# Delta-rule heads: the solved matrix leaves PSUM unweighted through ScalarE, and GpSimd puts the weights on the right-hand side

**Profiler page.** The page is one execution under the profiler, slowest core; times in us unless marked ns, Lnnn a source line. Parts: engine busy times, 40 slices in busy tenths (PEclk is TensorE's granted clock), DMA queues, the critical chain, the costliest instruction groups (busy, mean ns, idle before and its releaser), DMA issues.

```text
span 1107.0 us, 29061 instructions
## 1 busy us (share of the span) xinstructions
PE 1042.2 (94%) x12592; PEld 930.2 (84%) x12592; DVE 620.9 (56%) x1144; ACT 406.6 (37%) x680; POOL 385.3 (35%) x322
## 2 busy tenths in 40 slices
PE   5799999999899999999999999999969999999996
PEld 5688888888788788888888888887959998999995
DVE  7899999999855525426235245253524455444521
ACT  4456655555644422222213213222322333323310
POOL 7334434432321321421422422324333444344521
PEclk9799999999989999999999999999979999999998
DMA  7133333333325103000100000000043552345100
GB/s 200 52 83 83 90 83 88 92 95 93 108 70 157 54 13 143 22 8 29 29 29 8 22 29 1 1 29 1 22 174 115 164 160 88 95 139 165 53 16 27
DMA packets 41831, 81.12 MB, mean 73 GB/s; under 512 B 9455, under 2 KB 29695, under 8 KB 41688
## 3 DMA queue, kind: packets, MB, share of 16 engines
q1 hardware_dynamic: 36840, 68.62, 20.8%
q0 software_dynamic: 4864, 10.65, 3.4%
HBM read 65.07 MB, written 15.58 MB: 73 GB/s over the span
## 4 chain that ended last, share of the span: by engine, by line
PE 77%; DVE 14%; issue 4%; DMA 2%; ACT 1%; POOL 1%; SPq 1%; DVEq 0%; POOLq 0%
PE gps L1113 12%; PE vps L1113 12%; PE ops L1210 12%; PE vps L1220 12%; PE ops L1129 11%; DVE V L349 3%; PE gps L449 3%; DVE KQ L337 2%; PE ops L525 2%; PE ops L1150 2%; PE vps L435 2%; DVE T L354 2%; PE vps L439 2%; PE ops L435 1%; PE ops L499 1%
## 5 line engine op out<-in xcount | busy, mean ns | idle before, releaser
L819 POOL TENSOR_TENSOR hl<-hf,hh 128x512 fp32r<-128x512 f32 x62 | 81.0, 1306 | 267.7 <-ACT hh L897 267.7
L1113 PE MATMUL gps<-XT,WG 128*128 128x512 f32 x648 | 162.7, 396 | 1.6 <-POOL XT L808 1.6
L1113 PE MATMUL vps<-XT,WG 128*128 128x512 f32 x648 | 159.0, 390 | 0.2 <-DVE xt L946 0.2
L1113 PEld LDWEIGHTS vps<-XT,WG 128*128 128x128 f32 x648 | 121.6, 188 | 25.7 <-DVE hf L1039 0.6
L1113 PEld LDWEIGHTS gps<-XT,WG 128*128 128x128 f32 x648 | 119.6, 188 | 24.8 <-POOL XT L808 1.7
L1035 DVE TENSOR_TENSOR gs<-gps,sig 128x512 f32<-128x512 f32 x72 | 49.7, 691 | 149.6 <-ACT sig L890 149.6
L258 ACT ACTIVATE Tt<-vps 128x512 f16<-128x512 f32 x120 | 71.4, 596 | 124.6 <-PE vps L435 121.6
L1094 DVE SCALAR_TENSOR_TENSOR h2l<-vps,h2h 128x480 fp32r<-128x480 f32 x64 | 42.0, 657 | 111.6 <-ACT h2h L929 111.6
L1129 PE MATMUL ops<-WO,hh 128*128 128x400 f32 x480 | 97.9, 346 | 2.7 <-POOL hl L819 2.7
L1129 PEld LDWEIGHTS ops<-WO,hh 128*128 128x128 f32 x480 | 87.9, 188 | 8.5 <-POOL hl L819 4.0
L929 ACT ACTIVATE h2h<-vps 128x480 fp32r<-128x480 f32 x64 | 36.4, 569 | 155.3 <-PE vps L1220 155.3
(11 more groups left out here) (178 smaller groups left out, 2041.8 us busy)
## 6 DMA issues: line engine op xcount, KB each, us to landing
raw<-in_w_experts SPq DMA_DIRECT2D x32, 768.0 KB, 6.0
kvraw<-in_k SPq DMA_DIRECT2D x24, 192.0 KB, 2.4
kvraw<-in_v SPq DMA_DIRECT2D x24, 192.0 KB, 2.4
x<-Y SPq DMA_DIRECT2D x48, 96.0 KB, 2.3
xr<-x SPq DMA_DIRECT2D x24, 192.0 KB, 2.4
KQ<-in_k_feat SPq DMA_DIRECT2D x22, 192.0 KB, 3.0
KQ<-in_q_feat SPq DMA_DIRECT2D x22, 192.0 KB, 3.4
x<-yo SPq DMA_DIRECT2D x5, 768.0 KB, 3.5
```

The source lines that it names most:

```text
L819: pool.tensor_tensor(low(n), hf[:, f % 2], high(n), ALU.subtract).then_inc(hl_done, 1)
L1113: mm = pe.matmul(out, WG[:, f // 4, 2 * lo + which, k*512+(f%4)*128:k*512+(f%4+1)*128], X[:, par, k], start=(k == 0 and i == 0), stop=(k = ...
```

**Old kernel.**

- time, median of 3 runs: 1117.38 us (1113.5 to 1120.48)
- the profiled execution's own time: 1108.77 us
- its span: 1107.0 us
- busy over the span: PE 94%, PEld 84%, DVE 56%, ACT 37%, POOL 35%
- busy from 60 to 328 us (heads): PE 248.94, DVE 245.31, ACT 152.37, POOL 97.70 of 268.00 us
- granted TensorE clock in that stretch: 0.99

**Reference program.**

```python
def _attn_ref(q, k, v, beta):                      # 4 x 8 heads, 768 tokens, head_dim 48
    k_n = k / (norm(k) + 1e-06)
    for t in range(S):
        y[:, :, t] = einsum('bhd,bhde->bhe', q[:, :, t], state)
        v_old = einsum('bhde,bhd->bhe', state, kt)
        state = state + bt * einsum('bhd,bhe->bhde', kt, vt - v_old)
...
x = y as 3072 tokens x 384
x = moe(x)     # RMS norm, then (silu(x @ w_gate) * (x @ w_val)) @ w_out, width 1536
return moe2(x) # 8 experts, each token to its best one, width 1024
```

**Change tried.** ScalarE's new `solution` copies the solved matrix from PSUM to `T1` without weights, for both halves at the head of its iteration. VectorE's `scaled` goes. GpSimd's new `weigh` multiplies the right-hand side `R` by the weights in place, and TensorE's `chain_u` waits for that in place of `rhs`. In GpSimd's iteration the scaling of the values (`values`), which stood last and worked two chunks ahead, now follows `weigh` and works one chunk ahead. In the last chunk ScalarE's copies stand behind two parts of the token work.

```diff
@@ gpsimd
+        def weigh(m, b, h):
+            if h == 0: pool.wait_ge(lo_done[1], min(NCH, m + 2) * 2)
+            pool.wait_ge(r_done[h], m + 1)
+            pool.tensor_tensor(R[h][:], R[h][:], coef[:, b, units(h)].unsqueeze(2).to_broadcast([128, HP, D]), ALU.mult).then_inc(rs_done, 1)
...
         def body(n, b, rnd, par):
+            if not I(n, 1):
+                for h in range(2): weigh(n - 1, (b - 1) % NBUF, h)
+                if left(n, 1): values(n + 1, *at(b, rnd, 1))
             if left(n, 2): square(n + 2, *at(b, rnd, 2))
             if left(n, 1):
                 for h in range(2): low(n + 1, 1 - par, h)
             if left(n, 2):
                 scales(n + 2, at(b, rnd, 2)[0])
-                values(n + 2, *at(b, rnd, 2))
         iterations(pool, body)
-        pool.wait_ge(lo_done[1], NCH * 2)
+        for h in range(2): weigh(NCH - 1, (NCH - 1) % NBUF, h)
@@ scalar
+        def solution(m, h):
+            act.wait_ge(c_mm[h], m + 1)
+            act.wait_ge(u_mm[h], m)
+            act.activation(T1[h][:], pa[h], ACT.Copy).then_inc(t1_done[h], 1)
...
             chain = not I(n, 1); more = left(n, 1)
+            for h in range(2):
+                if chain: solution(m, h)
             for h in range(2): tt_copy(n, 0, h)
...
         next(late)
         next(late)
+        for h in range(2): solution(NCH - 1, h)
         for h in range(2): u_copy(NCH - 1, (NCH - 1) % NBUF, h)
@@ vector
-        def scaled(n, b, h):
-            dve.wait_ge(c_mm[h], n + 1)
-            dve.wait_ge(u_mm[h], n)
-            dve.tensor_tensor(T1[h][:], pa[h], coef[:, b, units(h)].unsqueeze(2).to_broadcast([128, HP, C]), ALU.mult).then_inc(t1_done[h], 1)
...
                     rhs(m, bm, h)
-                    scaled(m, bm, h)
                 grow(n, 0, h)
...
             rhs(NCH - 1, (NCH - 1) % NBUF, h)
-            scaled(NCH - 1, (NCH - 1) % NBUF, h)
@@ tensor, chain_u
             pe.wait_ge(t1_done[h], m + 1)
-            pe.wait_ge(r_done[h], m + 1)
+            pe.wait_ge(rs_done, 2 * m + h + 1)
```

More of the change, by code:

```diff
@@ L100, in attention @@
     e_mm = sem2("e_mm"); e_cp = sem2("e_cp"); c_mm = sem2("c_mm"); t1_done = sem2("t1_done")
-    ks_mm = sem2("ks_mm"); r_done = sem2("r_done"); u_mm = sem2("u_mm"); u_cp = sem2("u_cp"); s_mm = sem2("s_mm"); s_done = sem2("s_done"); y_mm = sem2("y_mm");
+    ks_mm = sem2("ks_mm"); r_done = sem2("r_done"); rs_done = sem("rs_done"); u_mm = sem2("u_mm"); u_cp = sem2("u_cp"); s_mm = sem2("s_mm"); s_done = sem2("s_done"); y_mm = sem2("y_mm");
     y_out = sem2("y_out")
```

**After the run.** New time over old: 1.0075, so slower.

The change makes the kernel slower: 1124.13 us median (1118.06 to 1130.39, 20 runs) against 1116.65 us (1108.03 to 1127.6, 20 runs). The ratio is 1.0075 with a 95% interval of 1.0052 to 1.0099, so about 8.4 us (0.0075 x 1116.65), 5.8 to 11.1.

The account below looks back on a forecast made before the run. VectorE and TensorE, both nearly full in the heads, were taken to bound the iteration by turns. 5 us gained (0.45 us in each of 11 iterations) less about 1 us lost at the heads' end gave 1113 us, range 1104 to 1119.

Parts of the forecast that it names:

- VectorE is relieved of 1.37 us an iteration: In each iteration of the heads, two VectorE instructions of 0.685 us go, 1.37 us an iteration.
- GpSimd's and ScalarE's new work hides there: In each iteration, two ScalarE copies of about 0.59 us and two GpSimd products of about 0.8 us should hide.
- 0.45 us an iteration, 5 us in all, is gained: Over the heads' 11 iterations, 0.45 us gained in each, 5 us together.
- The 0.45 us come from the second half: In each iteration, the second half's removed copy shifts grow, matrix, turn and the next grow forward by about 0.6 us.
- the first half's copy is mostly followed by an `rhs` that waits for TensorE anyway: In each iteration, the rhs after the first half's scaled mostly waits for TensorE's chain_ks anyway; no size given.
- Not all of the 1.37 us comes back: In each iteration, 0.45 us counted of the 1.37 us, as VectorE and TensorE bound it by turns.
- At the end of the heads about 1 us is lost: At the last chunk, ScalarE's copies follow token copies ending at 328.7 us, delaying chain_u; about 1 us lost.
- It would end slower, near 1124 us, if GpSimd's products came late in each iteration: In each iteration, late GpSimd products hold chain_u by 0.5 us or more, giving near 1124 us; no separate chance stated.

**Why the prediction was wrong.**

The main cause: the last chunk's weights on GpSimd stand ahead of 6.79 us of token work in GpSimd's queue that used to run in an idle stretch, and TensorE waits 11.15 us for what follows. With the change made in the last chunk alone the kernel took 1126.72 us against 1114.78, a ratio of 1.0098 (1.0063 to 1.0133). With the change everywhere but in the last chunk it took 1111.36 us, 0.9970 (0.9939 to 1.0001). With the whole change, but the two weight subtractions taken ahead of the last weights, it took 1118.55 us, 1.0027 (0.9993 to 1.0061).

The prediction was 1113 us, in a range of 1104 to 1119, as 5 us gained in the iterations less 1 us lost at the end of the heads; 1124.13 us was measured. The ratio says 8.4 us lost. Point by point:

- **VectorE is relieved of 1.37 us an iteration, and GpSimd's and ScalarE's new work hides there.** Right. In an iteration of the kernel after, GpSimd's products (0.829 us each) ended at 223.33 and 224.72 us, while the chain products that need them began at 226.40 and 227.81, about 3 us later each. ScalarE's copies took 0.596 us, in a stretch where it was idle.
- **0.45 us an iteration, 5 us in all, is gained.** Right for an undisturbed iteration: the shortest took 23.83 and 23.84 us in the two kernels with the old iterations (the kernel before, and the one with the change in the last chunk alone), and 23.38 to 23.42 us in the four with the new ones. The sum over all iterations is not settled. With this part alone the kernel was 3.3 us faster (6.8 us faster to 0.1 us slower). The other iterations are longer, up to 27.75 us, and vary from trace to trace for reasons that are not shown, so that nine of them together took 219.90 and 222.36 us with the old iterations and 218.34 to 222.68 us with the new.
- **The 0.45 us come from the second half; the first half's copy is mostly followed by an `rhs` that waits for TensorE anyway.** Wrong, so it is partly luck that 0.45 came out so close. Before the change 5 of 22 `rhs` waited for TensorE, 1.7 us in all; after it 17 did. In an undisturbed iteration the first half's copy gave 0.21 us (first to second `rhs` 1.46 instead of 1.67 us) and the second's 0.25 us (second `rhs` to `matrix` 1.41 instead of 1.66 us), where next to nothing and nearly the whole gain were expected.
- **Not all of the 1.37 us comes back, since VectorE and TensorE bound the iteration by turns.** Right. From 76 to 292 us TensorE's waits for VectorE's `grow` fell from 10.3 to 7.5 us, and VectorE's waits for TensorE rose at `matrix` from 2.6 to 7.1 us and at `rhs` from 1.1 to 5.1 us.
- **At the end of the heads about 1 us is lost, since the last ScalarE copies stand behind token copies that end at 328.7 us.** This is the step that failed. The order of ScalarE's queue was seen, but the token copies were taken to end when they did before. They depend, by way of VectorE, on GpSimd's token subtractions, and the prediction does not mention GpSimd's own queue at the last chunk: `weigh` waits there for `rhs`, and all token work behind it waits too. The first gate product started 16.48 us after the last chunk's `rhs` instead of 5.31, so 11.2 us were lost where 1 us was counted. To the second gate product it is 12.15 us, which less the 3.3 us gained in the iterations gives 8.9, beside the 8.4 that the ratio says.
- **How the loss divides.** Measured to the second gate product it is 12.15 us (23.91 instead of 11.76). With the weight subtractions first, 16.76 us: they hold 7.15. With ScalarE's last copies ahead of its second pair of token copies as well, 14.62 us: their place holds 2.1. That leaves 2.9 us, which no run takes apart. The trace shows 1.3 of them in TensorE's wait for GpSimd's other token subtractions (2.91 us instead of 1.58), which still stand behind the weights, and 1.5 in the two products after that wait, at a lower granted clock (3.10 and 2.84 us instead of 2.33 and 2.07).
- **It would end slower, near 1124 us, if GpSimd's products came late in each iteration.** The time that this rival gave is the measured one, by luck: it named the right engine, but the place is another. With the change in the iterations alone nothing was lost, and the last products hold `chain_u` not by their own lateness but by what they stand in front of.

The Trainium skill, on its page "TensorE: Matmul & The Clock Gate", in the section "Architectural detail: the array is 16× 32×32, not 1× 128×128", says that the queues of ScalarE and VectorE are strictly first in, first out, and that each GpSimd core's is too. The trace agrees for GpSimd: it was idle from 300.8 to 333.9 us, 33.13 us, ahead of the last weights, while the 6.79 us of work behind them had its input ready from 307.55 us on.

**What to carry to other kernels.**

Work that is moved to an idle engine takes a place in that engine's queue, and a wait at its head holds everything behind it: before moving it, list what the engine did next, above all where one stage ends and the next one's preparation is woven in. Repeated work should be priced apart for the last pass: the idle time that hides it in the loop may already be spoken for there, as GpSimd's was here by the token part's weights. When an engine shows a long idle stretch just ahead of the moved instruction, look for ready work behind it, and run that first.

**What the runs showed of the hardware beyond that.**

These waits of TensorE cost more than their length. After the 11.15 us wait the chain product took 3.65 us instead of 2.07, and the first gate product's nine matmuls 3.35 instead of 2.33: 2.6 us more. The windows of the kernel after show the granted clock (core: us, busy of PE, PEld, DVE, ACT and POOL, clock, DMA share, GB/s):

```profile
348.00:362.00 14.00, 14.00 (x138) 11.70 (x136) 5.13 (x5) 8.93 (x13) 2.33 (x1) 0.86 0.25 63
330.00:346.00 16.00, 4.98 (x126) 4.28 (x123) 4.61 (x10) 2.54 (x6) 11.69 (x8) 0.71 0.32 89
```

From 330 to 346 us TensorE was busy for 4.98 us at a mean clock of 0.71, and from 348 to 362 us, busy throughout, it still had 0.86. Closer in, the 3.58 us from 346.13 us on, in which the chain product runs, have a granted clock of 0.50, its lower level of 1.2 GHz; from 349.71 to 353 us it is 0.66, and from 353 us on 1.00, the upper level of 2.4 GHz. In the kernel with the subtractions first, after a wait of 4.39 us, the chain product took 3.65 us too, at 0.50. Where it did not wait, in the kernel before and in the one with the copies early as well, it took 2.07 us at 1.00. In the last of these the first gate product came after a wait of 2.91 us and took 3.10 us, at 0.72; in the kernel before it came after 1.58 us and took 2.33 us, at 1.00.

GpSimd's two-operand instruction of 128 x 384 took 0.829 us here. The Trainium skill, on its page "GPSIMD Engine Reference", section "3.1 Elementwise — side-by-side cycle accounting", measures about 2.6 cycles for an element of such an instruction; at that page's 1.2 GHz this gives an estimate of 832 ns, and the trace agrees at this size. At 128 x 768 it does not: `values` took 1.47 us, where the same figures give an estimate of 1.66.
